# Masks in fewer steps, a third buffer for keys and for attention weights, and a PSUM bank for the second tile

**Profile.** How to read it: one execution, slowest core, us unless ns; L and a number is a source line. 1 busy time by engine, 2 the same in 40 slices (tenths; PEclk the granted TensorE clock), 3 DMA queues, 4 the chain that set the end, 5 groups by cost and what they waited for, 6 DMA issues and landing times.

```text
span 1621.7 us, 25041 instructions
## 1 busy us (share of the span) xinstructions
PE 1608.1 (99%) x8469; PEld 1439.4 (89%) x8469; DVE 925.2 (57%) x1655; ACT 666.8 (41%) x1369; POOL 709.9 (44%) x524
## 2 busy tenths in 40 slices
PE   8999999999999999999999999999999999999999
PEld 7888778988998998998899899899889989989988
DVE  5676486554454456765445445567544567554553
ACT  4566323443443433444244343335434434333432
POOL 8554123443444435434444443444534445344451
PEclk9999999999999999999999999999999999999999
DMA  5544202212122121221212212122121222212211
GB/s 148 168 142 125 81 3 77 77 54 78 57 72 78 52 78 53 77 79 53 79 60 70 77 52 78 59 70 79 53 78 57 73 67 103 78 57 75 78 53 40
DMA packets 71377, 121.03 MB, mean 75 GB/s; under 512 B 5952, under 2 KB 18816, under 8 KB 71296
## 3 DMA queue, kind: packets, MB, share of 16 engines
q1 hardware_dynamic: 70720, 117.89, 22.4%
q10 hardware_dynamic: 576, 2.10, 0.4%
HBM read 116.83 MB, written 3.15 MB: 74 GB/s over the span
## 4 chain that ended last, share of the span: by engine, by line
PE 95%; DVE 3%; issue 1%; DMA 0%; SPq 0%; POOL 0%; ACT 0%; POOLq 0%; DVEq 0%; ACTq 0%
PE y_ps L1007 11%; PE y_ps L1006 11%; PE y_ps L1005 11%; PE h_ps L1005 11%; PE h_ps L1007 11%; PE h_ps L1006 11%; PE x_ps L1005 4%; PE x_ps L1007 4%; PE x_ps L1006 4%; PE pt_ps L1007 2%; PE pt_ps L1005 2%; PE s_ps L1007 2%; PE s_ps L1005 2%; PE s_ps L1006 2%; PE pt_ps L1006 2%; PE x_ps L724 2%
## 5 line engine op out<-in xcount | busy, mean ns | idle before, releaser
L1389 POOL TENSOR_TENSOR w_ops<-stage,w_ops 128x512 fp32r<-128x512 f32 x176 | 231.0, 1323 | 350.2 <-ACT w_ops L1384 350.2
L1408 POOL TENSOR_TENSOR w_lo<-stage,w_hi 128x1024 fp32r<-128x1024 f32 x88 | 209.6, 2403 | 397.7 <-ACT w_hi L1403 397.6
L1007 PE MATMUL y_ps<-w_hi,hh_lo 128*128 128x512 f32 x704 | 274.9, 390 | 0.0
L1006 PE MATMUL y_ps<-w_lo,hh_hi 128*128 128x512 f32 x704 | 274.7, 390 | 0.0
L1005 PE MATMUL y_ps<-w_hi,hh_hi 128*128 128x512 f32 x704 | 274.6, 390 | 0.0
L1655 ACT ACTIVATE work<-h_ps 128x384 f32<-128x384 f32 x88 | 43.3, 492 | 463.0 <-PE h_ps L1007 463.0
L1005 PE MATMUL h_ps<-x_sums,w_ops 128*128 128x384 f32 x528 | 176.7, 335 | 0.2 <-ACT work L1661 0.2
L1006 PE MATMUL h_ps<-x_sums,w_ops 128*128 128x384 f32 x528 | 176.4, 334 | 0.0
L1007 PE MATMUL h_ps<-x_sums,w_ops 128*128 128x384 f32 x528 | 176.4, 334 | 0.0
L1007 PEld LDWEIGHTS y_ps<-w_hi,hh_lo 128*128 128x128 f32 x704 | 132.1, 188 | 27.7
L1006 PEld LDWEIGHTS y_ps<-w_lo,hh_hi 128*128 128x128 f32 x704 | 132.1, 188 | 26.4
(11 more groups left out here) (250 smaller groups left out, 3721.7 us busy)
## 6 DMA issues: line engine op xcount, KB each, us to landing
stage<-moe_w SPq DMA_DIRECT2D x88, 1024.0 KB, 5.1
k_raw<-k_twice SPq DMA_DIRECT2D x28, 256.0 KB, 2.8
v_sb<-v_windows SPq DMA_DIRECT2D x20, 256.0 KB, 3.4
q_raw<-q_twice SPq DMA_DIRECT2D x28, 128.0 KB, 3.1
result<-acc SPq DMA_DIRECT2D x12, 256.0 KB, 2.0
stage<-moe_w ACTq DMA_DIRECT2D x4, 512.0 KB, 5.3
stage<-moe_w SPq DMA_DIRECT2D x4, 512.0 KB, 6.2
k_sb<-k_windows SPq DMA_DIRECT2D x6, 256.0 KB, 3.2
```

The lines of the kernel that those rows point to most:

```text
L1006: pe.matmul(dst, w_hi, m_lo, start=False, stop=False, skip_group_check=adds_on)
L1007: return pe.matmul(dst, w_lo, m_hi, start=False, stop=last, skip_group_check=adds_on)
L1389: pool.tensor_tensor(w1_op(i, 1), RAW_OPS[i], w1_op(i, 0).bitcast(F32), ALU.subtract).then_inc(ops_done, 1)
L1408: pool.tensor_tensor(lo, raw, hi.bitcast(F32), ALU.subtract).then_inc(w2_done, 1)
```

**Timings so far.**

- time, median of 3 runs: 1619.8 us (1619.69 to 1620.11)
- time of the profiled execution: 1623.51 us
- its span: 1621.7 us
- PE busy: 1608.1 us (99%)
- DVE, ACT, POOL busy: 925.2, 666.8, 709.9 us
- chain that ended last, PE's share: 95%
- PE busy in 20 to 30 us: 7.87 of 10 us
- PE busy in 80 to 120 us: 37.46 of 40 us
- PE busy in 300 to 1600 us: 1300.00 of 1300 us

**Task.**

```python
# B=2, H=8, S=768, head dim 64; n_global=8, n_local=96; 1536 tokens, D=512, F=1024
scores = q @ k.T / sqrt(64)
rel = pos[:, None] - pos[None, :]
is_global = pos[None, :] < n_global
is_local = (rel >= 0) & (rel < n_local)
keep = is_global | is_local
dist = where(is_global & ~is_local, n_local, abs(rel))
scores = where(keep, scores - slope[h] * dist, -1e9)
a = softmax(scores)              # sum + 1e-9
x = (a @ v) as [1536, 512]
for experts, mix in ((8, sinkhorn-balanced softmax(x @ w_gate)), (4, given shares)):
    x = sum over e of mix[:, e] * (relu(x @ w1[e]) @ w2[e])
```

**Patch.** The near masks take 7 counted steps on DVE instead of 10, and the far masks 4 on POOL instead of 10; both use that a distance enters only where a key is kept, and that a shared (global) key's distance is n_local. POOL builds its tables by pairs of heads: scale two, add two. Queries and keys get a third buffer, so that a load waits for the scores of three loads before instead of two. The attention weights use three buffers in all units instead of in the first 12. The products with the values of the second tile go to another PSUM bank, and their first no longer waits for x_done. The dummy products in steps 2 to 7 of the lead go from one call each to none (a call is one product, in the profile two passes). The first division moves behind the branch.

```diff
--- before.py
+++ after.py
@@ -52,7 +52,7 @@
     EXTRA = FC * (len(FIRST_BLOCKS) - NB)
     H_TILES, Y_TILES = NB * FC, NB * NT
     ALL_UNITS = BATCH * UNITS
-    WARM_UPS, MORE_WARM_UPS, WARM_IN_LEAD = 11, 5, (4, 5, 1)
+    WARM_UPS, MORE_WARM_UPS, WARM_IN_LEAD = 11, 5, (4, 5, 0)
 
 
     COLS = 2 * P
@@ -147,7 +147,7 @@
         limits_in = sem("limits_in")
         gate_in = sem("gate_in")
         mix_in = sem("mix_in")
-        qk_in = [sem(f"qk_in{i}") for i in range(2)]
+        qk_in = [sem(f"qk_in{i}") for i in range(3)]
         v_in = [sem(f"v_in{i}") for i in range(2)]
         ones_done = sem("ones_done")
         test_step = sem("test_step")
@@ -236,8 +236,13 @@
         acc.append(sb("acc2", [P, NT, D]))
 
 
-        p_sb.append(acc[0][:, 0, :].rearrange("p (par k) -> p par k", par=2))
-        THREE = LEAD_UNITS + 4
+
+        q_sb.append(acc[0][:, 1, :].rearrange("p (h k) -> p h k", k=P))
+        k_sb.append(acc[0][:, 2, :].rearrange("p (h k) -> p h k", k=WINDOW))
+
+
+        p_sb.extend(acc[i][:, 3, :].rearrange("p (par k) -> p par k", par=2) for i in (0, 2))
+        LATE_UNITS = 6 * PAIRS
 
         WIDE_UNITS = LEAD_UNITS + 4
 
@@ -255,7 +260,7 @@
                 pe.wait_ge(norm_done, before[-1] + 1)
 
         def probs_of(u):
-            return u % 3 if u < THREE else u % 2
+            return u % 3 if u % 3 < 2 or u < LATE_UNITS else 3
 
         def acc_tile(m):
             return acc[m // NT][:, m % NT, :]
@@ -337,15 +342,16 @@
             return (*ORDER[tile], s * HALF % PAIRS, s % 2)
 
         def load_queries_and_keys(sp, s):
-            b, t, first, buf = window_of(s)
-            if s >= 2:
-
-                sp.wait_ge(score_done, HALF * (s - 1))
+            b, t, first, _ = window_of(s)
+            buf = s % 3
+            if s >= 3:
+
+                sp.wait_ge(score_done, HALF * (s - 2))
             W = FIRST if t == 0 else WINDOW
             sp.dma_start(k_sb[buf][:, :, 0:W], k_windows[b, t, :, first:first + HALF, 0:W]).then_inc(qk_in[buf], 16)
-            if s == 0:
-
-                sp.wait_ge(zeros_done, 2)
+            if s < 3:
+
+                sp.wait_ge(zeros_done, s + 1)
             for par in range(2):
                 rows = slice(par * HD, (par + 1) * HD)
                 sp.dma_start(q_sb[buf][rows, par::2, :],
@@ -440,7 +446,7 @@
 
         def clear(dve):
             dve.memset(ones[:, :], 1.0).then_inc(ones_done, 1)
-            for i in range(2):
+            for i in range(3):
                 dve.memset(q_sb[i][:, :, :], 0.0).then_inc(zeros_done, 1)
 
         ng, nl = limits[:, 0:1], limits[:, 2:3]
@@ -462,66 +468,38 @@
 
             eng.wait_ge(far, far_steps[0])
 
-        def find_kept(dve, part):
-
-            r, k, loc, kp = (x[:, part] for x in (rel, key, local, kept))
-
-            first_step(dve.scalar_tensor_tensor(loc, r, nl, loc, ALU.is_lt, ALU.mult))
-            first_steps_done(dve)
-            first_step(dve.scalar_tensor_tensor(kp, k, ng, loc, ALU.is_lt, ALU.max))
-            first_steps_done(dve)
-            first_step(dve.tensor_tensor(k, kp, loc, ALU.subtract))
-            first_steps_done(dve)
-
-        def find_distances(dve, part):
-            r, k, loc, kp = (x[:, part] for x in (rel, key, local, kept))
-
-            first_step(dve.tensor_tensor(r, r, loc, ALU.mult))
-
-            first_step(dve.tensor_scalar(kp, kp, -1.0, -MASKED * INV_SCALE, ALU.add, ALU.mult))
-            first_steps_done(dve)
-            first_step(dve.scalar_tensor_tensor(r, k, nl, r, ALU.mult, ALU.add))
-            first_steps_done(dve)
-
-        def far_masks(pool):
-
-            r, k, loc, kp = (x[:, SEG_A:SEG_A0] for x in (rel, key, local, kept))
-
-            far_step(pool.tensor_scalar(kp, r, nl, None, ALU.is_lt))
-            far_steps_done(pool)
...
-            far_step(pool.tensor_tensor(r, k, r, ALU.add))
-            far_steps_done(pool)
+        BELOW = -MASKED * INV_SCALE
 
         def first_masks(dve):
 
 
+            near, shared, own = slice(SEG_A0, TABLE), slice(SEG_A0, SEG_B), slice(SEG_B, TABLE)
             dve.wait_ge(iota_done, 8)
-            dve.tensor_scalar(ident[:, :], rel[:, SEG_B:TABLE], 0.0, None, ALU.is_equal).then_inc(ident_done, 1)
-            first_step(dve.tensor_scalar(local[:, :], rel[:, :], 0.0, None, ALU.is_ge))
+            dve.tensor_scalar(ident[:, :], rel[:, own], 0.0, None, ALU.is_equal).then_inc(ident_done, 1)
+            first_step(dve.tensor_scalar(local[:, near], rel[:, near], 0.0, None, ALU.is_ge))
             dve.wait_ge(limits_in, 32)
             first_step(dve.tensor_copy(limits[:, :], limits_i[:, :]))
             first_steps_done(dve)
-            find_kept(dve, slice(SEG_A0, TABLE))
-
-            first_step(dve.tensor_copy(kept[:, SEG_A0:SEG_B], key[:, SEG_A0:SEG_B]))
-            first_step(dve.memset(local[:, SEG_A0:SEG_B], 0.0))
+            first_step(dve.scalar_tensor_tensor(local[:, near], rel[:, near], nl, local[:, near], ALU.is_lt, ALU.mult))
             first_steps_done(dve)
-            find_distances(dve, slice(SEG_A0, TABLE))
+
+            first_step(dve.scalar_tensor_tensor(kept[:, shared], key[:, shared], ng, local[:, shared], ALU.is_lt, ALU.is_gt))
+            first_step(dve.tensor_scalar(kept[:, own], local[:, own], -1.0, BELOW, ALU.add, ALU.mult))
+            first_step(dve.tensor_scalar(rel[:, shared], rel[:, shared], 0.0, nl, ALU.mult, ALU.add))
+            first_steps_done(dve)
+            first_step(dve.tensor_scalar(kept[:, shared], kept[:, shared], -1.0, BELOW, ALU.add, ALU.mult))
+            first_steps_done(dve)
+
+        def far_masks(pool):
+
+
+            far_keys, shared, past = slice(SEG_A, SEG_A0), slice(SEG_A, SEG_A + GLOBALS), slice(SEG_A + GLOBALS, SEG_A0)
+            far_step(pool.tensor_scalar(kept[:, past], rel[:, past], nl, None, ALU.is_lt))
+            far_step(pool.tensor_scalar(kept[:, shared], key[:, shared], ng, None, ALU.is_lt))
+            far_step(pool.tensor_scalar(rel[:, shared], rel[:, shared], 0.0, nl, ALU.mult, ALU.add))
+            far_steps_done(pool)
+            far_step(pool.tensor_scalar(kept[:, far_keys], kept[:, far_keys], -1.0, BELOW, ALU.add, ALU.mult))
+            far_steps_done(pool)
 
         def slope_of(h):
 
@@ -532,23 +510,24 @@
             dve.scalar_tensor_tensor(table[:, h, near], rel[:, near], slope_of(h), kept[:, near],
                                      ALU.mult, ALU.add).then_inc(table_done, 1)
 
-        NEAR_STEPS = 10
+        NEAR_STEPS = 7
 
         def build_tables(pool, heads, part, begun, done):
 
 
             for h in heads:
-                pool.tensor_scalar(table[:, h, part], rel[:, part], slope_of(h), None, ALU.mult).then_inc(begun, 1)
-            for i, h in enumerate(heads):
-                pool.wait_ge(begun, i + 1)
-                pool.tensor_tensor(table[:, h, part], table[:, h, part], kept[:, part], ALU.add).then_inc(done, 1)
+                for i in (h, h + 1):
+                    pool.tensor_scalar(table[:, i, part], rel[:, part], slope_of(i), None, ALU.mult).then_inc(begun, 1)
+                for i in (h, h + 1):
+                    pool.wait_ge(begun, i - heads[0] + 1)
+                    pool.tensor_tensor(table[:, i, part], table[:, i, part], kept[:, part], ALU.add).then_inc(done, 1)
 
         def tables_gpsimd(pool):
 
             pool.wait_ge(tab, NEAR_STEPS)
-            build_tables(pool, range(4, HEADS), slice(SEG_A0, TABLE), near_begun, near_done)
+            build_tables(pool, range(4, HEADS, 2), slice(SEG_A0, TABLE), near_begun, near_done)
             far_masks(pool)
-            build_tables(pool, range(HEADS), slice(SEG_A, SEG_A0), far_begun, far_done)
+            build_tables(pool, range(0, HEADS, 2), slice(SEG_A, SEG_A0), far_begun, far_done)
 
         def split_gate_weights(dve):
             dve.wait_ge(gate_in, 16)
@@ -621,11 +600,16 @@
             dve.tensor_tensor(p_sb[probs_of(u)][:, :, 0:W], scaled, sm.unsqueeze(2).to_broadcast([P, 2, W]),
                               ALU.mult).then_inc(norm_done, 1)
 
+        def x_bank(tile):
+
+            return (h_ps[1][:, :] if tile == 1 else x_ps[:, :, :].rearrange("p h k -> p (h k)")
+                    ).rearrange("p (h k) -> p h k", k=P)
+
         def x_low(dve, tile):
 
             dve.wait_ge(x_hi_done, tile + 1)
             tok = slice(tile * P, (tile + 1) * P)
-            dve.tensor_tensor(x_lo[:, :, tok], x_ps[:, :, :], x_hi[:, :, tok].bitcast(F32),
+            dve.tensor_tensor(x_lo[:, :, tok], x_bank(tile), x_hi[:, :, tok].bitcast(F32),
                               ALU.subtract).then_inc(x_done, 1)
 
         def begin_vector(dve, u):
@@ -664,7 +648,7 @@
         def x_high(act, tile):
 
             act.wait_ge(pv_done, PAIRS * (tile + 1))
-            act.activation(x_hi[:, :, tile * P:(tile + 1) * P], x_ps[:, :, :], ACT.Copy).then_inc(x_hi_done, 1)
+            act.activation(x_hi[:, :, tile * P:(tile + 1) * P], x_bank(tile), ACT.Copy).then_inc(x_hi_done, 1)
 
```

(30 more changed lines are left out.)

**Forecast.** PE was taken to bound nearly the whole span, with the change acting only in the first 120 us. Lead 1.9 plus third weight buffer 3.0 made 4.9 us, giving 1614.9 us, between 1610.8 and 1617.9.

**After the run.** The edit hardly moved the run time (-0.17%).

In the first comparison the changed kernel took 1616.19 us in the median of 12 executions (1614.41 to 1621.61), the kernel before 1620.14 us (12 executions, 1619.69 to 1620.97); ratio 0.9983, 95% interval 0.9976 to 0.9991. A second comparison, on another chip, gave 1614.60 us (8 executions, 1614.29 to 1618.52) against 1619.84 us (25 executions, 1619.56 to 1621.32); ratio 0.9974, interval 0.9963 to 0.9984. So the median gain is 4.0 us in one and 5.2 us in the other, and the changed kernel spreads four to seven us where the kernel before, in these two, spreads less than two.

A forecast was written before the change was run, and what follows sets the result against it.

The forecast's parts named there:

- this mechanism: Behind the lead, a unit's bias waits for the transposition that frees its buffer; a third buffer saves about 0.45 us each, 3.0 us.
- The lead moves by 1.9 us.: First 120 us: the load of unit 10's queries, issued behind unit 3's value product, comes 1.9 us sooner.
- Pairing the tables: In the lead, POOL's table of heads 4 and 5 loses the scalings of 6 and 7 ahead of it, about 1.2 us.
- the missing dummies: In the lead, each dummy call removed ahead of unit 3's value product gives 0.22 us, three of them 0.7 us.
- PE's next wait that stays: In the lead, other dummies and the x_done wait stand before the wait for unit 10's queries, which landed at 30.0 us.
- PE idles some 2.5 us before unit 10, and the clock falls as it does now.: In the lead, PE idles some 2.5 us for unit 10's queries; the clock falls to 1.2 GHz, costing about 3.3 us.
- the forecast's good side: Likelier good outcome: the clock fall behind the pause in the lead is avoided, giving 1611.6 us; no separate chance given.
- With no dummies the clock falls: Strongest slower case, in the lead: clock falls earlier, stays low some 15 us more, costs over 7 us; no separate chance.
- the slower side: The case of an earlier, longer clock fall, 1622 us; slower by over 0.2% was given chance 0.04.
- The shorter masks free POOL, but nothing waits for it.: Shorter masks free POOL about 4 us sooner, but PE waits for neither far tables nor weight pieces; no gain counted.

**Why the time came out inside the forecast, and where its reasons were wrong.**

**The main cause.** Attention works in units, each one tile of 128 queries and one pair of heads, and four make a tile; the first steps are a lead, before the first expert's products begin. The gain comes mainly from the third buffer of attention weights in all units. Put alone into the kernel before it brought 3.3 us (1616.58 against 1619.87 us); taken out of the changed kernel it cost 3.9 us (1618.46 against 1614.60 us). The whole change brings 5.2 us where the clock mostly holds (1614.60 against 1619.84 us in a repeated comparison on another chip). The kernel before shows seven times what happens with two buffers (one of them here; start, duration, what ran):

```profile
46.12 1.06 PE s_ps L693 x4
47.18 0.45 PE pt_ps L707 x4
47.76 0.42 DVE p_sb L605
48.19 0.34 DVE p_sb L605
48.64 0.18 DVE shares_of L618
48.84 0.70 DVE p_sb L621
49.59 1.13 PE s_ps L693 x4
```

The scores of a unit (L693) are done at 47.18 us, but its bias (L605) starts only at 47.76 us, behind the transposition (L707) of the unit two before, which still reads the buffer that the bias will write. So the division (L621) ends late, and the next scores, which need the PSUM bank that it frees, come about half a us late: 4.1 us in all. With the third buffer in the kernel before six of the seven waits went and one of 0.5 us stayed; in the whole change all seven went, and without the buffer 4.1 us came back. The forecast named this mechanism and gave it 3.0 us: right in kind, short by 0.3 to 0.9 us. It took off the 0.45 us of the transposition per wait (which makes 3.15 us, not 3.0), while the whole wait went, 0.59 us in the mean; why the rest of each wait went too is not shown.

**"The lead moves by 1.9 us."** Mis-sized. Between two executions at the full clock, the first expert product moved from 32.93 us (the kernel before with the third weight buffer alone) to 31.71 us: 1.2 us, and the two traces of the changed kernel differ by 0.2 us there (31.51 us in the other). Pairing the tables gives 0.56 us of it in the traces (0.84 us in the medians) instead of 1.2 us, and the missing dummies 0.55 us (0.35 us in the medians), against 0.7 us. The step that failed is the claim that PE's next wait that stays is the one for unit 10's queries, whose load comes as much sooner as PE does. PE did come 1.75 us sooner to the value product of unit 4 (20.41 instead of 22.16 us), but the values had not landed: it stood 1.24 us, and began 1.20 us sooner. At unit 8's scores another 0.36 us went to their queries. Both loads stood beside the first expert's weights. The wait at unit 10 came and went: 1.50 us in the profiled execution of before, none in the trace with the third weight buffer alone, 0.62 us with the old order of tables, none with the change.

**"PE idles some 2.5 us before unit 10, and the clock falls as it does now."** Wrong, and the number survived only because the same fall, 3.3 us (3.4 by its own rows: 5 x 0.41 + 5 x 0.27), was assumed on both sides. The forecast read one profiled execution as the typical one. That execution took 1623.51 us, against a median of 1619.8 us which was on the same page; it had a pause of 1.50 us and 3.4 us of lost clock, and of 42 later executions one had a mean clock below 1.000. How many had the pause alone the mean clock doesn't tell. In the changed kernel's profile there is no wait at unit 10 (the scores run at 27.34 us). So the forecast's good side, 1611.6 us with the fall avoided, could not come: the median of before has no fall that could be saved. This is also why the two profiles differ by 8.6 us: 3.4 us by which this execution exceeded the first median (1620.14 us), and 5.2 us from there to the profiled execution of the changed kernel (1614.91 us).

**"With no dummies the clock falls": kept as a remote risk.** It is the reason why the first comparison gave 1616.19 us and a gain of only 4.0 us: 7 of its 12 executions had a fall, and the median of the other five is 1614.91 us. With the dummies of the lead's steps 2 to 7 gone, 14 of 41 executions of three kernels had a mean clock below 1.000; with them, 1 of 66 of four kernels (the profiled execution of before, whose clock fell too, is not among them). Pair by pair: the changed kernel 9 of 20, and 0 of 14 with the dummies back (with either order of tables); the kernel before 1 of 42, and 4 of 11 with them out. The changed kernel with two weight buffers again had no dummies and yet only 1 of 10. Taken out of the kernel before alone, they brought half a us at best and a median 0.4 us worse, with 4 of 11 executions at 1621.5 us and more. In the changed kernel the executions with a fall took 1616.1 to 1621.6 us, those without 1614.3 to 1615.8 us. Putting the dummies back costs 0.35 us in the median of the same comparison (1614.95 against 1614.60 us), but the mean falls from 1615.55 us (8 executions) to 1614.93 us (6); over all twenty executions of the changed kernel, on two chips, the mean is 1616.66 us. The forecast was right that a fall costs several us, up to 7 us in single executions; as a matter of medians, which it forecast, the slower side did not come. What was not shown is where in the changed kernel the clock falls, as no trace caught a fall, and whether the missing products or the longer pauses that they leave bring it about.

The Trainium skill, "TensorE: Matmul & The Clock Gate", section "What's actually happening", says that the clock has just two levels, 1.2 and 2.4 GHz. The microsecond rows of before agree (1.00 and 0.50, others only where it switches). The same section says that the same kernel shows different numbers of slow products at its start from run to run. The changed kernel, 1614.3 to 1621.6 us with its clock, varies from run to run too, but no run here shows that its slow products lie at the start.

**"The shorter masks free POOL, but nothing waits for it."** True of the kernel before, wrong behind the third buffer. With the long masks one wait of 0.5 us remained before the scores at 65.3 us, at the end of a chain through all of POOL's work; PE was busy 78.90 us of 40 to 120 us with the third buffer alone and 79.51 us with the whole change, whose last piece of the expert weights leaves POOL at 54.3 us instead of 57.8 us. Taking one limit away made the next one, POOL, count. In medians the short masks, the third key buffer and the other PSUM bank bring 0.8 us together (1616.58 us with the third weight buffer alone; 1615.79 us with these three added); no run has the masks alone.

**The sum.** 3.7 us more PE work done in 40 to 120 us (79.51 - 75.85) and 1.2 us in the lead make 4.9 us, against 5.2 us measured at the full clock; the falls give 1.2 us of it back in the median of the first comparison. Built up step by step, the medians are 1619.87 us before, 1616.58 with the third weight buffer, 1615.79 with short masks, third key buffer and other bank, 1614.95 with the tables by pairs (on another chip) and 1614.60 us with the dummies gone. The forecast's 4.9 us were 3.0 for the weight buffer, 1.9 for the lead and nothing for the rest, so that it came so near is luck in part: 0.7 us too much for the lead stood against 0.3 us too little for the buffer and 0.8 us put at nothing. The old wait for x_done at 22.2 us (0.7 us) is gone, and the wait for the values stands in its place.

**What to carry to other kernels.**

Before reading a single profile, compare its time and its mean clock with the other executions: here 3.4 us of a 1621.7 us span were clock lost in that execution, more than the largest term of the effect looked for (3.3 us for the third weight buffer). Where PE waits for a chain that starts with a buffer coming free, another buffer can take the entire wait, not only the instruction that held it; then look which engine's chain is next. Dummy products in a lightly used stretch are paid for in tenths of a us and judged by the spread, not by the best execution: their removal won half a us at best and lost up to seven.

**What the runs showed of the hardware that was not expected.**

A pause of PE of 1.50 us, in a stretch of small products, was followed by 6.8 us at the lower clock; similar stretches with pauses of 1.24 and 0.36 us (the changed kernel) or 0.8 and 0.3 us (the same with the dummies put back) passed at the full clock in their profiles. Taking out two product passes of 0.11 us each per step, 0.22 us of some two us, changed how often the clock falls: from 1 in 42 executions to 4 in 11 in the kernel before, from 0 in 14 to 9 in 20 in the changed one. It also lengthened PE's pauses for landings, so which of the two counts is open.

Landing times in the lead depend on what is under way beside them: queries of 64 KB took up to 5.19 us in the changed kernel while the 2 MB of the first expert's weights were being loaded, and 2.9 to 3.1 us in the median of 0 to 36 us. Work that is brought forward by a us does not bring those transfers forward by as much. The values of unit 4 were issued 1.1 us sooner than before (15.99 against 17.08 us) and took 5.6 instead of 4.8 us, so they landed at most 0.3 us sooner; the queries of unit 8, also issued 1.1 us sooner, landed at most 0.2 us sooner than in the trace with the third weight buffer alone (estimates from issue and longest landing time). That the weights are the reason fits the busy share of the DMA engines, 1.03 in 14 to 20 us, but no run moved them.
